# A fifth g buffer, down products one slot later in the filling, and a new order where the second network joins

### What does this kernel compute?

```python
def attention(q, kv, w_sr):                    # q: 2 x 12288 x 128, kv: 2 x 384 x 32 x 128
    kv_pool = kv.reshape(B, H // 4, 4, W // 4, 4, C).mean(axis=(2, 4))
    k = v = kv_pool.reshape(B, -1, C) @ w_sr   # 768 keys
    s = scale * (q @ k.transpose(0, 2, 1))
    a = np.exp(s - s.max(-1, keepdims=True))
    a /= a.sum(-1, keepdims=True) + 1e-09
    return a @ v

def network1(x, w_in, w_out):                  # w_in: 128 x 2048, w_out: 2048 x 128
    h = x @ w_in
    return (h * np.cos(h)) @ w_out

def network2(x, w_in, w_out):
    h = x @ w_in
    return (h * (1.0 / (1.0 + np.exp(-1.702 * h)))) @ w_out

out = network2(network1(attention(q, kv, w_sr).reshape(24576, 128)))
```

### What was edited?

- g gets a fifth buffer, used by the first 13 steps in the order 3, 0, 4, 1, 2; later steps use four buffers as before.
- In slots 4 to 11 the down product is that of step s-4 instead of s-3 (slot 3 has none); slot 12 has those of steps 8 and 9, and slots 13 to 15 those of 10, 11 and 12, as before.
- `up2` comes last on TensorE in slot 13 too, no longer in slot 12 alone.
- ScalarE rounds g in steps 1, 2, 3, 5, 6, 7, 9, 10 instead of 1, 2, 4, 5, 7, 8, 10, and always after the cosine (and the turns) of its slot.
- The first eviction of x2 stands at the head of slot 12 on ScalarE and VectorE, not at the end of slot 11; in slots 12 and 13 the cosine and the multiplication stand ahead of the second network's work.
- In slot 11 the turns and the angle reduction stand ahead of the cosine and the multiplication, as in the slots before it.

```diff
--- before.py
+++ after.py
@@ -66,7 +66,10 @@
     TAIL2 = (SLOTS2 - HEAD2) % BODY + BODY
     GELU = 1.702
     LINE = 512
-    BY_SCALAR = [1, 2, 4, 5, 7, 8, 10]
+    BY_SCALAR = [1, 2, 3, 5, 6, 7, 9, 10]
+    FIVE = 13
+    RING = [3, 0, 4, 1, 2]
+    DOWN1_EARLY = [[]] * 4 + [[i] for i in range(PAIRS)] + [[8, 9], [10], [11], [12]]
 
 
     KH = KT // 2
@@ -134,7 +137,8 @@
     w_raw = put("w_raw", [P, 4 * F], F32)
     place[0] = kv_at
     g1, g1_lo, turns, g1_hi = [], [], [], []
-    for n in range(4):
+
+    def put_g1(n):
         g1_at = place[0]
         g1.append(put(f"g1_{n}", [P, PAIR], F32))
         place[0] = g1_at
@@ -142,6 +146,9 @@
         place[0] = g1_at
         turns.append(put(f"turns{n}", [P, PAIR], I32))
         g1_hi.append(put(f"g1_hi{n}", [P, PAIR], F32R))
+
+    for n in range(4):
+        put_g1(n)
     x1_raw, x1_lo, x1_hi = [], [], []
     for n in range(2):
         x1_at = place[0]
@@ -149,6 +156,7 @@
         place[0] = x1_at
         x1_lo.append(put(f"x1_lo{n}", [P, TOK], F32R))
         x1_hi.append(put(f"x1_hi{n}", [P, TOK], F32R))
+    put_g1(4)
     assert place[0] <= kv_end
     place[0] = kv_end
     shared = place[0]
@@ -309,6 +317,10 @@
     def within(r, p, lag):
 
         return not isinstance(r, int) or 0 <= r * BODY + p - lag < STEPS
+
+    def ring(i, p):
+
+        return RING[i % 5] if isinstance(i, int) and i < FIVE else p % 4
 
     def buffer1(s, p):
 
@@ -539,7 +551,7 @@
                     round_x1(s - PREPARE, s - PREPARE, 1)
 
             def split_g1(i, p):
-                static = isinstance(i, int)
+                static, at = isinstance(i, int), ring(i, p)
                 others = sum(2 for n in BY_SCALAR if not static or n < i)
                 for k in range(2):
                     t = slice(k * TOK, (k + 1) * TOK)
@@ -548,11 +560,11 @@
                     else:
                         pool.wait_ge(g1_ready, i * 2 + (k + 1))
                         pool.sem_inc(g1_taken, 1)
-                        nc.gpsimd.tensor_copy(g1_hi[p % 4][:, t],
-                                              g1[p % 4][:, t]).then_inc(g1_hi_ready, 1)
+                        nc.gpsimd.tensor_copy(g1_hi[at][:, t],
+                                              g1[at][:, t]).then_inc(g1_hi_ready, 1)
                         pool.wait_ge(g1_hi_ready, i * 2 + (k + 1 - others))
-                    nc.gpsimd.tensor_tensor(g1_lo[p % 4][:, t], g1[p % 4][:, t],
-                                            g1_hi[p % 4][:, t].bitcast(F32),
+                    nc.gpsimd.tensor_tensor(g1_lo[at][:, t], g1[at][:, t],
+                                            g1_hi[at][:, t].bitcast(F32),
                                             ALU.subtract).then_inc(g1_lo_ready, 1)
 
             for r, p in steps(pool, STEPS, BODY, BODY, BODY):
@@ -744,7 +756,7 @@
                     pe.wait_ge(g1_lo_ready, i * 2 + (k + 1))
                     t, f = slice(k * TOK, (k + 1) * TOK), p % PAIRS * 2 + k
                     last = product(y1_of(c), w1_out_hi[:, f, :], w1_out_lo[:, f, :],
-                                   g1_hi[p % 4][:, t], g1_lo[p % 4][:, t],
+                                   g1_hi[ring(i, p)][:, t], g1_lo[ring(i, p)][:, t],
                                    f == 0, f == FT - 1)
                 if p % PAIRS == PAIRS - 1:
                     last.then_inc(y1_summed, 1)
@@ -788,13 +800,17 @@
                     up1(r * BODY + p, p, r * 2 + p // PAIRS)
                 if within(r, p, DOWN2):
                     down2(r * BODY + (p - DOWN2), (p - DOWN2) % BODY, r * 2 + (p - DOWN2) // PAIRS)
-                late = isinstance(r, int) and r * BODY + p == UP2
+                early = isinstance(r, int) and r * BODY + p < FIVE + DOWN1
+                late = early and r * BODY + p in (UP2, UP2 + 1)
                 if within(r, p, UP2) and not late:
                     up2(r * BODY + (p - UP2), (p - UP2) % BODY, r * 2 + (p - UP2) // PAIRS)
-                if within(r, p, DOWN1):
+                if early:
+                    for i in DOWN1_EARLY[r * BODY + p]:
+                        down1(i, i, i // PAIRS)
+                elif within(r, p, DOWN1):
                     down1(r * BODY + (p - DOWN1), (p - DOWN1) % BODY, r * 2 + (p - DOWN1) // PAIRS)
                 if late:
-                    up2(0, 0, 0)
+                    up2(p - UP2, p - UP2, 0)
 
         @block.scalar
         def _(act):
@@ -853,7 +869,7 @@
             round_values(2)
             def count_turns(i, p):
                 act.wait_ge(h1_ready, i + 1)
-                nc.scalar.activation(turns[p % 4][:, :], h1[buffer1(i, p)], ACT.Copy, bias=0.25,
+                nc.scalar.activation(turns[ring(i, p)][:, :], h1[buffer1(i, p)], ACT.Copy, bias=0.25,
                                      scale=1.0 / (2 * math.pi)).then_inc(turns_ready, 1)
 
             pieces = {SB - 10: 0, SB - 9: 1, SB - 6: 2, SB - 5: 3, SB - 2: 4, SB - 1: 5}
@@ -889,7 +905,7 @@
 
             def cosine(i, p):
                 act.wait_ge(angle_ready, i + 1)
-                nc.scalar.activation(g1[p % 4][:, :], g1[p % 4][:, :], ACT.Sin,
+                nc.scalar.activation(g1[ring(i, p)][:, :], g1[ring(i, p)][:, :], ACT.Sin,
                                      bias=half_pi[:, :]).then_inc(cos_ready, 1)
 
             def gelu(j, p):
@@ -903,7 +919,7 @@
 
             def round_g1(i):
                 act.wait_ge(g1_ready, i * 2 + 2)
-                nc.scalar.activation(g1_hi[i % 4][:, :], g1[i % 4][:, :],
+                nc.scalar.activation(g1_hi[ring(i, i)][:, :], g1[ring(i, i)][:, :],
                                      ACT.Copy).then_inc(g1_hi_by_scalar, 1)
 
             def round_x2(c, n):
@@ -915,25 +931,25 @@
                 if static and r * BODY + p == 2:
                     store_x1(CHUNKS - 1, (CHUNKS - 1) % 2, (CHUNKS - 1) // 2)
                 c, evict = (p - DOWN1 - PAIRS) // PAIRS, p % PAIRS == DOWN1
-                first = static and r * BODY + p == DOWN1 + PAIRS
-                if evict and within(r, p, DOWN1 + PAIRS) and not first:
+                first = static and r * BODY + p == UP2
+                if first:
+                    round_x2(0, 0)
+                elif evict and within(r, p, DOWN1 + PAIRS) and not (static and r * BODY + p < UP2):
                     round_x2(r * 2 + c, c % 2)
+                filling = static and r * BODY + p < UP2
+                joining = static and r * BODY + p in (UP2, UP2 + 1)
+                if filling and r * BODY + p > 0:
+                    count_turns(r * BODY + p, p)
+                if joining:
+                    cosine(p - 1, p - 1)
                 if within(r, p, UP2 + 1):
                     gelu(r * BODY + (p - UP2 - 1), (p - UP2 - 1) % BODY)
-                filling = static and r * BODY + p < UP2 - 1
-                rounding = static and r * BODY + p - 2 in BY_SCALAR
-                if filling and r * BODY + p > 0:
-                    count_turns(r * BODY + p, p)
-                if filling and rounding:
-                    round_g1(r * BODY + p - 2)
-                if within(r, p, 1):
+                if within(r, p, 1) and not joining:
                     cosine(r * BODY + (p - 1), (p - 1) % BODY)
-                if rounding and not filling:
-                    round_g1(r * BODY + p - 2)
                 if within(r, p, 0) and not filling:
                     count_turns(r * BODY + p, p)
-                if first:
-                    round_x2(0, 0)
+                if static and r * BODY + p - 2 in BY_SCALAR:
+                    round_g1(r * BODY + p - 2)
 
             act.wait_ge(y_blocks_ready, CHUNKS)
             for j in range(P // BLK // 2, P // BLK):
@@ -1074,7 +1090,7 @@
                         split_x1(s - (SB - 6), s - (SB - 6))
             def reduce_angle(i, p):
                 dve.wait_ge(turns_ready, i + 1)
-                nc.vector.scalar_tensor_tensor(g1[p % 4][:, :], turns[p % 4][:, :], -2 * math.pi,
+                nc.vector.scalar_tensor_tensor(g1[ring(i, p)][:, :], turns[ring(i, p)][:, :], -2 * math.pi,
                                                h1[buffer1(i, p)], ALU.mult,
                                                ALU.add).then_inc(angle_ready, 1)
 
@@ -1085,8 +1101,8 @@
                 dve.wait_ge(cos_ready, i + 1)
                 for k in range(2):
                     t = slice(k * TOK, (k + 1) * TOK)
-                    nc.vector.tensor_tensor(g1[p % 4][:, t], h1[buffer1(i, p)][:, t], g1[p % 4][:, t],
-                                            ALU.mult).then_inc(g1_ready, 1)
+                    nc.vector.tensor_tensor(g1[ring(i, p)][:, t], h1[buffer1(i, p)][:, t],
+                                            g1[ring(i, p)][:, t], ALU.mult).then_inc(g1_ready, 1)
 
             def lower_g2(j, p, between=None):
                 parts = (slice(0, TOK), slice(TOK, PAIR)) if halves(j) else (slice(0, PAIR),)
@@ -1115,9 +1131,14 @@
```

(15 more changed lines are left out.)

### What did one profiled run look like?

One profiled execution on the slowest core, in us unless ns is written; L12 is line 12 of the kernel. 1 busy time (PEld: TensorE's weight loads), 2 busy tenths in 40 slices (PEclk: granted clock), 3 DMA queues, 4 the chain that ended last, 5 costly groups with the idle time before them and its releaser, 6 DMA issues.

```text
span 2681.9 us, 42560 instructions
## 1 busy us (share of the span) xinstructions
PE 2658.3 (99%) x13346; PEld 2254.1 (84%) x13346; DVE 2098.5 (78%) x2772; ACT 1919.0 (72%) x2497; POOL 2028.8 (76%) x1904
## 2 busy tenths in 40 slices
PE   8999999999999999999999999999999999999999
PEld 7999999977888888888888888888888888888887
DVE  7888888877777777777777777777777777777775
ACT  4777777777777777777777777777777777777776
POOL 3887677568787878777777778787778777777773
PEclk9999999999999999999999999999999999999999
DMA  7323222200000000000000000000000000000000
GB/s 201 71 47 84 67 48 47 57 20 5 16 16 8 16 8 16 8 16 8 16 8 16 8 16 14 9 16 8 16 8 16 8 16 8 16 8 16 12 9 12
DMA packets 219124, 67.65 MB, mean 25 GB/s; under 512 B 202448, under 2 KB 203088, under 8 KB 218192
## 3 DMA queue, kind: packets, MB, share of 16 engines
q1 hardware_dynamic: 218032, 67.07, 10.9%
q10 hardware_dynamic: 1056, 0.13, 0.0%
HBM read 42.01 MB, written 25.17 MB: 25 GB/s over the span
## 4 chain that ended last, share of the span: by engine, by line
PE 97%; DVE 1%; POOL 1%; ACT 1%; DMA 0%; issue 0%; SPq 0%; POOLq 0%
PE psum L569 31%; PE psum L570 31%; PE psum L571 31%; PE psum L709 5%; POOL g_lo L554 0%; PE psum L668 0%; DMA kv_all<-in_kv 0%; ACT g_hi L906 0%; ACT turns L856 0%; DVE probs_t_lo L1009 0%; PE psum L630 0%; DVE neg_max L993 0%; POOL g_hi L551 0%; DVE g L1088 0%; DVE x_lo L1016 0%
## 5 line engine op out<-in xcount | busy, mean ns | idle before, releaser
L554 POOL TENSOR_TENSOR g_lo<-g,g_hi 128x512 fp32r<-128x512 f32 x768 | 1123.2, 1463 | 67.6 <-ACT g_hi L906 7.2
L1097 DVE TENSOR_TENSOR g_lo<-g,g_hi 128x1024 fp32r<-128x1024 f32 (+1 forms) x396 | 599.5, 1514 | 430.6 <-ACT g L901 425.3
L551 POOL CAST g_hi<-g 128x512 fp32r<-128x512 f32 x754 | 533.2, 707 | 359.9 <-DVE g L1088 359.9
L899 ACT ACTIVATE g_hi<-psum 128x1024 fp32r<-128x1024 f32 (+1 forms) x396 | 398.0, 1005 | 435.4 <-PE psum L571 435.4
L569 PE MATMUL psum<-g_hi,w_lo 128*128 128x512 f32 x1536 | 599.5, 390 | 6.1 <-POOL g_lo L554 5.5
L569 PE MATMUL psum<-x_hi,w_lo 128*128 128x512 f32 x1536 | 601.7, 392 | 0.9 <-ACT g L901 0.7
L571 PE MATMUL psum<-x_hi,w_hi 128*128 128x512 f32 x1536 | 598.1, 389 | 0.0
L570 PE MATMUL psum<-x_lo,w_hi 128*128 128x512 f32 x1536 | 598.0, 389 | 0.0
L570 PE MATMUL psum<-g_lo,w_hi 128*128 128x512 f32 x1536 | 597.6, 389 | 0.0
L571 PE MATMUL psum<-g_hi,w_hi 128*128 128x512 f32 x1536 | 597.6, 389 | 0.0
L1088 DVE TENSOR_TENSOR g<-psum,g 128x512 f32<-128x512 f32 x768 | 490.5, 678 | 5.8 <-ACT g L892 5.8
(11 more groups left out here) (78 smaller groups left out, 3037.6 us busy)
## 6 DMA issues: line engine op xcount, KB each, us to landing
x_dram<-x_out SPq DMA_DIRECT2D x48, 256.0 KB, 2.3
x_raw<-x_dram SPq DMA_DIRECT2D x48, 256.0 KB, 2.8
out<-y_blocks SPq DMA_DIRECT2D x190, 64.0 KB, 2.3
q_blocks<-in_q SPq DMA_DIRECT2D x188, 64.0 KB, 2.2
kv_all<-in_kv SPq DMA_DIRECT2D x4, 1536.0 KB, 11.5
kv_all<-in_kv SPq DMA_DIRECT2D x5, 1024.0 KB, 8.9
w_raw<-in_moe_w_in SPq DMA_DIRECT2D x2, 1024.0 KB, 7.2
kv_all<-in_kv SPq DMA_DIRECT2D x2, 512.0 KB, 14.8
```

Of the source, the lines that this page charges most:

```text
L551: nc.gpsimd.tensor_copy(g1_hi[p % 4][:, t], g1[p % 4][:, t]).then_inc(g1_hi_ready, 1)
L554: nc.gpsimd.tensor_tensor(g1_lo[p % 4][:, t], g1[p % 4][:, t], g1_hi[p % 4][:, t].bitcast(F32), ALU.subtract).then_inc(g1_lo_ready, 1)
L899: nc.scalar.activation(g2_hi[p % 2][:, t], h2[buffer2(j)][:, t], ACT.Silu, scale=GELU)
L1097: nc.vector.tensor_tensor(g2_lo[p % 2][:, t], g2[p % 2][:, t], g2_hi[p % 2][:, t].bitcast(F32), ALU.subtract).then_inc(g2_lo_ready, 1)
```

### How long did it take before?

| | before |
|---|---|
| median of three runs | 2683.49 us |
| the profiled execution's own time | 2683.63 us |
| its span in the trace | 2681.9 us |
| TensorE matmul busy | 2658.3 us (99%) |
| VectorE busy | 2098.5 us (78%) |
| GpSimd busy | 2028.8 us (76%) |
| ScalarE busy | 1919.0 us (72%) |
| granted TensorE clock | 1.0 |

### What happened to the run time?

Run time stayed within half a per cent, down by 0.18%.

The kernel after takes 2678.36 us (median of 20 runs, 2678.10 to 2679.68), the kernel before 2683.45 us in runs on the same chip. The ratio is 0.9982 with a 95% interval of 0.9977 to 0.9988, which is 5.1 us less. The profiled execution took 2679.37 us, its span is 2677.6 us.

The account below looks back on a forecast made before the run. TensorE, busy 99% of the span, was taken as the bound: 19 products (26.2 us) plus about 2.7 us of stalls start the second network 4.6 us earlier, join effects cancelling; forecast 2678.9 us, range 2676.6 to 2681.6 us.

Parts of the forecast that it names:

- a change of less than 0.2%: Whole kernel: time within 0.2% of before, chance 0.61; faster by over 0.2% had 0.33, slower by over 0.2% 0.06.
- the lag and the eighth rounding in one sum: Filling: later down products and GpSimd's load, followed slot by slot, together start the second network 4.6 us earlier.
- The up product of step 4 was to start as before: Filling: the up product at 578.74 us keeps its start, waiting for VectorE's multiply with three h buffers.
- GpSimd was to fall behind at steps 4, 8 and 9: Filling: GpSimd's work on g falls behind TensorE's 2.76 us per slot at these steps, about 2.7 us of stalls.
- the 26.2 us that the forecast gave to 19 products: Filling, from step 4's up product: 19 products take 26.2 us; without stalls the second network starts at 605.0 us.
- The second network was to start near 607.7 us: End of the filling: its first product starts near 607.7 us instead of 612.31 us, 4.6 us earlier.
- The wait of 0.67 us for ScalarE at the join: At 615.97 us: this wait may go, against some delay on ScalarE from one rounding more; counted as equal.

### Why the forecast held, and where its steps missed

The forecast was 2678.9 us, in a range of 2676.6 to 2681.6 us; measured were 2678.36 us, a gain of 5.1 us where 4.6 us were forecast. It gave 0.61 to a change of less than 0.2%; the measured one is 0.18 to 0.19%, and its 95% interval reaches 0.23%, so on which side of 0.2% it fell was close.

**Main cause: the down products come one slot later, into a fifth g buffer.** In the kernel before, the down product of step s-3 came up before GpSimd had its low part: 13 waits, 5.5 us in all, in the filling. One slot later 4 waits and 2.0 us are left. With the lag alone put back the kernel took 2685.9 us, 7.6 us more than after the change, and had 16 such waits of 8.4 us in all. With the lag and its buffer as the only change it took 2681.0 us, 2.5 us less than before. "Consistent bubbles", the same gap repeated on the engine that should be full, can mean too few buffers, says the Trainium skill (Perfetto Trace Analysis, Optimization Strategy). The trace agrees only in part. The kernel with the old lag kept all five buffers and still had the 16 waits, so the buffer alone doesn't remove them; what it does is make room for the lag. By the program's order, with four buffers the turns of step s would overwrite the g of step s-4 before its down product had read it. No run here tries the lag with four.

**The other two parts.** The new join (the order in which the second network's first work comes in) is worth 1.1 us in runs of like clock. The new rounding (eight steps on ScalarE instead of seven, after the cosine) is worth 1.6 us in the runs at full clock and 0.3 us in those with the fall of the clock; the medians of all runs, 2679.8 and 2678.4 us, mix the two. The rounding pays only with the lag: with the old lag and both other parts new, the kernel is 2.5 us slower than before the change. The trace puts this loss down to the rounding: the up product of step 11, ahead of everything that the join changes, starts 3.0 us later, and the second network 3.4 us later (615.72 us against 612.31 us); the join wins 1.1 us of that back. A rounding behind the cosine makes the low part later and the multiply earlier. With the short lag TensorE waits for the low part; with the long one, when the rounding goes first, it waits for the multiply (3.8 us in 5 waits, of which 2.2 us are one that the new rounding has too). So at full clock the gain of 5.2 us is about 2.5 us of the lag alone and 2.7 us of the two other parts on top of it. The forecast counted the lag and the eighth rounding in one sum and didn't see that the new rounding would have cost time without the lag. Which half of it does so, the order or the choice of steps, is not shown by a run of its own.

**The up product of step 4 was to start as before, since it waits for the multiply.** Right: 578.63 us against 578.74 us, with a wait of 2.2 us, as three h buffers remain.

**GpSimd was to fall behind at steps 4, 8 and 9, with 2.7 us of stalls in all.** Right as to the place: TensorE waits for the low part at these steps and nowhere else in the slots that follow. In the trace of the kernel after in which the clock stays at full speed these waits are 0.72, 0.69, 0.27 and 0.29 us, 2.0 us in all, each with a late start behind it (the second matmul starts 0.34 us after the first, where 0.23 us is usual). The size was a little low: from the up product of step 4 to the second network this trace has 29.4 us, 3.2 us more than the 26.2 us that the forecast gave to 19 products.

**The second network was to start near 607.7 us.** In that same trace it starts at 608.07 us, 0.4 us later than forecast. In the trace with the fall of the clock it starts at 609.47 us, 1.8 us later.

**First miss: the clock.** The forecast took every product at full speed. A wait of 2.2 us, new with the change, is followed in some executions by about 3.4 us at a granted clock of 0.50, the level of 1.2 GHz of the two; six matmuls of one product then start within 2.57 us (580.27 to 582.84) where they take 1.37 us at full speed. That makes two groups: 12 of 20 runs of 2678.10 to 2678.43 us and 8 of 2679.05 to 2679.68 us, 1.1 us apart. With the hole filled by one down product, all 11 runs stayed at full speed, and the time was 2678.3 us. The gate passes either half or all of the pulses, by the Trainium skill (TensorE: Matmul & The Clock Gate, Part 1), and the trace agrees: the stretches between the edges show 0.50 and 1.00 alone.

**Second miss: the join.** The forecast set the wait of 0.67 us for ScalarE at the join against delays that it left out, and counted zero. The wait went, with the late starts around it: between the start of the second network and the end of the kernel, 4.24 us of gain grow to 5.3 us (spans of 2681.9 and 2676.6 us). With the join put back alone the wait of 0.67 us returned and 1.1 us was lost.

The two misses have opposite signs. In the runs at full clock the gain is 5.2 us against 4.6 us forecast, in the others 4.1 us. So the mechanism of the filling was foreseen, but that the median came within 0.5 us of the forecast is in part luck.

**What didn't matter.** The idle stretch of 2.2 us looks like the largest loss after the change, but putting the down product of step 0 into it won nothing (2678.3 us, against 2678.2 us for the runs at full clock): the up product of step 5 then waited for the multiply of step 2, and from 592.8 us on the two traces agree within 0.07 us. Behind it ScalarE has no idle time from 583 to 587 us, and then GpSimd limits. Busy time by stretch in the kernel after at full clock (PE, PEld, DVE, ACT, POOL, granted clock, DMA share, GB/s):

```profile
583.00:587.00 4.00, 4.00 (x20) 3.28 (x19) 3.28 (x5) 4.00 (x5) 3.19 (x3) 1.00 0.00 0
587.00:591.00 4.00, 4.00 (x18) 3.02 (x17) 3.77 (x5) 3.70 (x5) 3.92 (x5) 1.00 0.25 66
591.00:595.00 4.00, 3.28 (x14) 2.36 (x13) 3.44 (x5) 3.47 (x4) 3.92 (x4) 1.00 0.01 4
```

ScalarE is full first (4.00 of 4), then GpSimd (3.92 of 4), and only there TensorE waits again (3.28 of 4).

### What carries over to other kernels?

When the engine that should be full waits a little at every step for the end of a chain of other engines, let the consumer run one step later and pay with one more buffer. Then look again at the order on the helper engines, since what was urgent may now have slack and the other result become urgent. Here the lag alone won 2.5 us and the new rounding up to 1.6 us on top of it, but the same rounding with the old lag lost some 3 us in the filling. Before a hole is filled, follow the helper engines through it: filling this one won nothing. A hole on TensorE may still slow the clock behind it, so compare runs and traces of the same granted clock; the medians of all runs put the rounding at 1.4 us, where like with like gives 1.6 and 0.3 us.

### What was unexpected of the hardware?

A single wait of 2.2 us on TensorE was followed by a fall of the granted clock to 0.50 for about 3.4 us in 8 of 20 executions and not in the other 12; the same wait of 2.21 us stands in a trace with the fall and in one without. With the join put back, with the rounding put back and with both put back the wait of 2.2 us stays, a mean clock of 0.999 came in 7, 6 and 9 of 11 runs, and each of the three traces has the fall. Without the hole (11 runs with it filled, 11 with the old lag) the mean clock was 1.000 in all 22.

What the fall costs is not the same in every kernel. In the kernel after it was 1.1 us. With the old rounding the runs with the fall (2679.56 to 2679.77 us) were even a little shorter than those without (2679.80 to 2680.11 us); why is open.
